# First head pair of an attention and mixture-of-experts kernel: operands placed by engine copies in the place of DMA moves

**Profile.** How to read it: one execution, slowest core, us unless ns; L and a number is a source line. 1 busy time by engine, 2 the same in 40 slices (tenths; PEclk the granted TensorE clock), 3 DMA queues, 4 the chain that set the end, 5 groups by cost and what they waited for, 6 DMA issues and landing times.

```text
span 505.2 us, 8872 instructions
## 1 busy us (share of the span) xinstructions
PE 473.0 (94%) x2988; PEld 355.5 (70%) x2989; DVE 337.8 (67%) x794; ACT 269.8 (53%) x550; POOL 40.7 (8%) x58
## 2 busy tenths in 40 slices
PE   5499899999999999999999967999999999999994
PEld 2176566767667666675666635998989898989893
DVE  2077577767768777779777584858586776768641
ACT  2067466665666656665666442737364554647330
POOL 7100000000000000000022040010100000010101
PEclk9989899999999999999999979999999999999998
DMA  5858355595566759735624227375755748393300
GB/s 135 191 121 199 70 127 125 171 215 161 124 148 189 169 131 325 183 129 121 189 102 147 91 85 273 114 272 195 249 205 208 250 153 307 109 346 105 144 1 28
DMA packets 59213, 83.44 MB, mean 165 GB/s; under 512 B 29936, under 2 KB 32752, under 8 KB 59185
## 3 DMA queue, kind: packets, MB, share of 16 engines
q1 hardware_dynamic: 56624, 75.55, 51.8%
q0 software_dynamic: 2560, 7.52, 4.3%
HBM read 47.24 MB, written 16.81 MB: 127 GB/s over the span
## 4 chain that ended last, share of the span: by engine, by line
PE 82%; DVE 6%; SPq 4%; DMA 4%; issue 1%; POOL 1%; ACT 1%; POOLq 0%; DVEq 0%; ACTq 0%
PE score_ps L1021 18%; PE score_ps L1036 18%; PE score_ps L878 14%; PE pv_ps L906 13%; PE pT_ps L891 10%; DMA hi_mask<-mask_rows 2%; SPq L264 2%; PE prep_ps L848 2%; PE prep_ps L918 2%; PE prep_ps L838 2%; DVE negmax L618 2%; PE pT_ps L1006 1%; PE prep_ps L919 1%; SPq L268 1%; DVE probsT L632 1%
## 5 line engine op out<-in xcount | busy, mean ns | idle before, releaser
L618 DVE TENSOR_REDUCE negmax<-score_ps 128x1 f32<-128x768 f32 x96 | 91.8, 956 | 61.0 <-PE score_ps L878 57.8
L466 ACT ACTIVATE probs<-score_ps,exp_bias,exp_scale 128x768 f32<-128x768 f32 x96 | 95.3, 992 | 10.6 <-DVE exp_bias L622 4.5
L478 ACT ACTIVATE probsT<-pT_ps 128x384 f32<-128x384 f32 x96 | 47.0, 490 | 84.5 <-PE pT_ps L891 83.4
L906 PE MATMUL pv_ps<-probsT,v_in 128*64 128x384 f32 x384 | 82.5, 511 | 0.7 <-ACT xT_half L486 0.7
L891 PE MATMUL pT_ps<-ident,probs 128*128 128x128 f32 x576 | 79.4, 274 | 2.4 <-DVE probsT L632 2.3
L891 PEld LDWEIGHTS pT_ps<-ident,probs 128*128 128x128 f32 x576 | 68.8, 142 | 8.0 <-issue 5.0
L878 PE MATMUL score_ps<-hi_mask 128*128 128x384 f32 x192 | 60.4, 396 | 9.1 <-POOLq L398 6.7
L878 PEld LDWEIGHTS score_ps<-hi_mask 128*128 128x128 f32 x192 | 29.5, 194 | 54.8 <-issue 54.8
L545 ACT ACTIVATE w_hi<-w_raw 128x512 fp32r<-128x512 f32 x64 | 40.0, 625 | 35.1 <-PE score_ps L1036 35.1
L632 DVE COPY probsT<-pT_ps 128x384 f32<-128x384 f32 x96 | 52.9, 551 | 2.1 <-PE pT_ps L891 2.1
L1036 PE MATMUL score_ps<-w_hi,h_hi 128*128 128x512 f32 x128 | 51.0, 399 | 0.0
(11 more groups left out here) (131 smaller groups left out, 612.8 us busy)
## 6 DMA issues: line engine op xcount, KB each, us to landing
w_raw<-in_moe_w SPq DMA_DIRECT2D x16, 2048.0 KB
dispatch<-zero_row SPq DMA_DIRECT2D x6, 1028.0 KB, 5.5
lo_hi<-low_high SPq DMA_DIRECT2D x15, 384.0 KB, 4.7
lo_hi<-high_low SPq DMA_DIRECT2D x15, 384.0 KB, 6.0
slots<-dispatch SPq DMA_DIRECT2D x8, 514.0 KB, 3.7
q_in<-in_q SPq DMA_DIRECT2D x32, 96.0 KB, 2.6
k_in<-in_k SPq DMA_DIRECT2D x16, 192.0 KB, 3.1
v_in<-in_v SPq DMA_DIRECT2D x8, 384.0 KB, 3.9
```

The costliest lines, as they stand in the source:

```text
L466: act.activation(probs[:, t % NP, :].rearrange("p (a c) -> p a c", a=2), score_ps[t % 2][:, :, 0:HALF], ACT.Exp, bias=exp_bias[:, t:t + 1] ...
L478: act.activation(probsT[:, j // JH, h, JH:J, (j % JH) * P:(j % JH + 1) * P], pT_ps[1][:, 0:HALF].rearrange("p (a c) -> p a c", a=JH), ACT. ...
L618: ve.tensor_reduce(negmax[:, t:t + 1], score_ps[t % 2][:, :, 0:HALF], AX.XY, ALU.max, negate=True).then_inc(s.max_done, 1)
L906: last = pe.matmul(pv_ps[D * h:D * h + D, 0:HALF], v_in[:, par, h, kt, :], probsT[:, half, h, kt, :], start=(kt == 0), stop=(kt == J - 1))
```

**Timings so far.**

| what | value |
| --- | --- |
| time, median of 3 runs (lowest to highest) | 508.27 us (507.28 to 509.91) |
| profiled execution: span from first to last instruction | 505.2 us (its own time is not listed) |
| mean granted TensorE clock over the span | 0.979 |
| TensorE busy | 473.0 us, 94% |
| VectorE busy | 337.8 us, 67% |
| ScalarE busy | 269.8 us, 53% |
| GpSimd busy | 40.7 us, 8% |
| TensorE's share of the chain that ended last | 82% |
| ScalarE copy of 128x384 from PSUM (mean) | 490 ns |
| GpSimd fill of 64x3072 (mean) | 2,652 ns |

**Computes.**

```python
q_bits = (np.einsum('bhsd,dk->bhsk', q, proj) > 0).astype(np.int64)
k_bits = (np.einsum('bhsd,dk->bhsk', k, proj) > 0).astype(np.int64)
q_bucket = np.sum(q_bits * powers, axis=-1)        # powers = 2 ** arange(6)
k_bucket = np.sum(k_bits * powers, axis=-1)
mask = q_bucket[:, :, :, None] == k_bucket[:, :, None, :]
scores = scale * np.matmul(q, k.transpose(0, 1, 3, 2))
scores = np.where(mask, scores, -1000000000.0)
attn = softmax(scores)                             # with + 1e-09 in the divisor
x = np.matmul(attn, v)                             # then [B*S, H*D] = [1536, 512]
...
expert_idx = np.argmax(x @ w_gate, axis=1)
h = np.maximum(np.einsum('ecd,edf->ecf', disp, w1), 0.0)    # capacity slots per expert
y = np.einsum('ecf,efd->ecd', h, w2)
out[i] = gate_w[i] * y[expert_idx[i], pos[i]]
```

**Modification.** Pair 0 has no DMA moves any more. GpSimd copies the high parts that stay on their partitions and ScalarE those that change from one half of the partitions to the other; VectorE copies the low parts. Mask rows are written straight into `hi_mask` by VectorE, four pieces of 12 partitions x 384 for each head. To have the bits of head 1 on partition groups that begin at a multiple of 32, head 1 is hashed a second time into `pv_ps`, with its own projection weights. VectorE does head 0 whole and then head 1; the first score tile waits for head 0 alone and the second for head 1. The load of v for pair 0 is issued before the other work of its queue, and the filler matmuls ahead of the first scores go from 7 to 1. Pairs 1 to 7 keep their moves, with the counts of their waits shifted.

```diff
--- before.py
+++ after.py
@@ -128,13 +128,13 @@
 
         low_high = sb("low_high", [P, 2, S], fp32r, att)
         high_low = sb("high_low", [P, 2, S], fp32r, att)
-        proj_w = sb("proj_w", [P, 32], fp32, att)
+        proj_w = sb("proj_w", [P, 2, 32], fp32, att)
         bits01 = sb("bits01", [P, HALF], fp32, att)
         mask_rows = sb("mask_rows", [P, HALF], fp32r, att)
 
         lo_hi = [sb(f"lo_hi{par}", [P, 2, 2, S], fp32r, att) for par in range(2)]
 
-        assert 16 * J * D + D // 2 + 2 * HALF + 4 * S >= KC * F + FT * DM
+        assert 16 * J * D + D + 2 * HALF + 4 * S >= KC * F + FT * DM
         hi_mask = [sb(f"hi_mask{par}", [P, 2, 2, S], fp32r, att) for par in range(2)]
         v_in = sb("v_in", [P, 2, 2, J, D], fp32, att)
         proj_in = sb("proj_in", [P, 2 * BITS], fp32, att)
...
@@ -258,13 +258,13 @@
                 sp.dma_start(v_in[:, par, :, :, :].rearrange("p h j d -> p h (j d)"),
                              v_pairs[:, bass.ds(2 * i, 2), :]).then_inc(s.v_loaded, 16)
 
-            def move_parts(par, n=8):
-
-                for dst, src in part_moves(par)[0:n]:
+            def move_parts(par):
+
+                for dst, src in part_moves(par):
                     sp.dma_start(dst, src).then_inc(s.parts_moved, 16)
 
-            def move_masks(par, n=8):
-                for dst, src in mask_moves(par)[0:n]:
+            def move_masks(par):
+                for dst, src in mask_moves(par):
                     sp.dma_start(dst, src).then_inc(s.masks_moved, 16)
 
             def prepare(i, par, qk=True):
@@ -274,7 +274,7 @@
                 sp.wait_ge(s.v_loaded, i * 16)
                 sp.wait_ge(s.pv_done, i * 2 - 2)
                 load_v(i, par)
-                sp.wait_ge(s.masks_done, i + 1)
+                sp.wait_ge(s.masks_done, i)
                 move_masks(par)
                 if qk:
                     load_qk(i + 2, par)
@@ -287,12 +287,8 @@
                              zero_row[:, None, 0:DM].broadcast_to([P, FILL_OUT, DM])).then_inc(s.zeroed, 16)
 
 
+            load_v(0, 0)
             sp.wait_ge(s.low_ready, UNITS)
-            move_parts(0, 4)
-            sp.wait_ge(s.rows_zeroed, 1)
-            sp.wait_ge(s.masks_done, 1)
-            move_masks(0, 6)
-            load_v(0, 0)
             load_qk(2, 0)
 
             sp.wait_ge(s.const_v, 1)
@@ -305,7 +301,7 @@
             move_parts(1)
             sp.wait_ge(s.v_loaded, 16)
             load_v(1, 1)
-            sp.wait_ge(s.masks_done, 2)
+            sp.wait_ge(s.masks_done, 1)
             sp.wait_ge(s.rows_zeroed, 2)
             move_masks(1)
             load_qk(3, 1)
...
@@ -387,15 +383,14 @@
                     channel_multiplier=JH).then_inc(s.const_g, 1)
 
 
-            gp.wait_ge(s.low_ready, UNITS)
-            for dst, src in part_moves(0)[4:]:
-                gp.dma_start(dst, src).then_inc(s.first_moved, 16)
-            gp.wait_ge(s.masks_done, 1)
-            for dst, src in mask_moves(0)[6:]:
-                gp.dma_start(dst, src).then_inc(s.first_moved, 16)
-            gp.wait_ge(s.first_moved, 6 * 16)
-            gp.sem_inc(s.parts_moved, 4 * 16)
-            gp.sem_inc(s.masks_moved, 2 * 16)
+
+            gp.wait_ge(s.const_g, 5)
+            gp.wait_ge(s.high_ready, 2)
+            gp.tensor_copy(hi_mask[0][0:D, 0, 0], high_low[0:D, 0].bitcast(fp32)).then_inc(s.high_placed, 1)
+            gp.wait_ge(s.high_ready, UNITS)
+            gp.tensor_copy(hi_mask[0][0:D, 1, 0], low_high[0:D, 1].bitcast(fp32)).then_inc(s.high_placed, 1)
+            gp.tensor_copy(lo_hi[0][0:D, 1, 0], low_high[0:D, 1].bitcast(fp32)).then_inc(s.high_placed, 1)
+            gp.tensor_copy(lo_hi[0][D:P, 0, 1], high_low[D:P, 0].bitcast(fp32)).then_inc(s.high1_kept, 1)
 
             def dispatch_half(u):
                 gp.wait_ge(s.rows_ready, u + 1)
@@ -452,7 +447,13 @@
 
                 x, cols = u // 2, slice(u % 2 * HALF, (u % 2 + 1) * HALF)
                 if u == 0 and bank_ps is prep_ps:
-                    act.wait_ge(s.parts_moved, i * MOVES)
+                    if isinstance(i, int) and i == 1:
+                        act.wait_ge(s.high_placed, 3)
+                        act.wait_ge(s.high1_kept, 1)
+                        act.wait_ge(s.high_shifted, 4)
+                        act.wait_ge(s.low_placed, 4)
+                    else:
+                        act.wait_ge(s.parts_moved, i * MOVES - MOVES)
                     act.wait_ge(s.bits_ps, i)
                 act.wait_ge(s.prep_T, i * UNITS + u + 1)
                 act.activation((high_low, low_high)[x][:, x, cols], bank_ps[:, 0:HALF], ACT.Copy,
@@ -504,6 +505,11 @@
 
             for u in range(UNITS):
                 prep_high(0, u, first_ps[u])
+
+            act.wait_ge(s.high_ready, UNITS)
+            for dst, src in ((lo_hi[0][D:P, 0, 0], high_low[0:D, 0]), (hi_mask[0][0:D, 0, 1], high_low[D:P, 0]),
+                             (hi_mask[0][0:D, 1, 1], low_high[D:P, 1]), (lo_hi[0][0:D, 1, 1], low_high[D:P, 1])):
+                act.activation(dst, src.bitcast(fp32), ACT.Copy).then_inc(s.high_shifted, 1)
             pair(0, 0, prev=False, warm=False)
             pair(1, 1, prev_warm=False)
             with act.Fori(1, PAIRS // 2 - 1) as m:
@@ -588,9 +594,9 @@
             ve.wait_ge(s.vchain, 4)
             ve.tensor_reduce(bit_off[:, 4:5], bit_off[:, 0:4], AX.X, ALU.add)
             for h in range(2):
-                last = ve.tensor_copy(proj_w[D * h:D * h + D, 2 * BITS * h:2 * BITS * h + 2 * BITS],
-                                      proj_in[D * h:D * h + D, :])
-            last.then_inc(s.const_v, 1)
+                ve.tensor_copy(proj_w[D * h:D * h + D, 0, 2 * BITS * h:2 * BITS * h + 2 * BITS],
+                               proj_in[D * h:D * h + D, :])
+            ve.tensor_copy(proj_w[D:P, 1, 0:2 * BITS], proj_in[D:P, :]).then_inc(s.const_v, 1)
 
             def prep_low(i, u, bank_ps):
 
@@ -600,14 +606,42 @@
                                         (high_low, low_high)[x][:, x, cols].bitcast(fp32), ALU.mult,
                                         ALU.subtract).then_inc(s.low_ready, 1)
 
+            def place_low(h):
+
+                ve.wait_ge(s.low_ready, UNITS)
+                own = slice(D * h, D * h + D)
+                for dst, src in ((lo_hi[0][0:D, 0, h], low_high[own, 0]), (lo_hi[0][D:P, 1, h], high_low[own, 1])):
+                    ve.tensor_copy(dst, src.bitcast(fp32)).then_inc(s.low_placed, 1)
+
+            def place_masks(h):
+
+                if h == 0:
+                    ve.wait_ge(s.bits_ps, 1)
+                else:
+                    ve.wait_ge(s.head1_bits, 1)
+                    ve.wait_ge(s.mask_placed, 4)
+                ve.tensor_scalar(bits01[:], (prep_ps, pv_ps)[h][:, 0:HALF], 0.0, bit_off[:, 4:5], ALU.is_gt,
+                                 ALU.subtract).then_inc(s.bits_sbuf, 1)
+                ve.wait_ge(s.bits_sbuf, h + 1)
+                if h == 0:
+                    ve.wait_ge(s.rows_zeroed, 1)
+                for x in range(2):
+                    for half in range(2):
+                        r = 64 * x + 32 * half
+                        ve.tensor_scalar(hi_mask[0][D:D + 2 * BITS, x, h, half * HALF:(half + 1) * HALF],
+                                         bits01[r:r + 2 * BITS, :], (1.0, BIG)[x], None,
+                                         ALU.mult).then_inc(s.mask_placed, 1)
+
             def masks(i, warm=True):
 
+                if not warm:
+                    ve.wait_ge(s.mask_placed, 8)
                 ve.wait_ge(s.bits_ps, i + 1)
                 ve.tensor_scalar(bits01[:], prep_ps[:, 0:HALF], 0.0, bit_off[:, 4:5], ALU.is_gt,
                                  ALU.subtract).then_inc(s.bits_sbuf, 1)
-                ve.wait_ge(s.bits_sbuf, i + 1)
+                ve.wait_ge(s.bits_sbuf, i + 2)
                 if warm:
-                    ve.wait_ge(s.masks_moved, i * MOVES)
+                    ve.wait_ge(s.masks_moved, i * MOVES - MOVES)
                 ve.tensor_scalar(mask_rows[:], bits01[:], mask_scale[:, 0:1], None,
                                  ALU.mult).then_inc(s.masks_done, 1)
 
@@ -645,7 +679,7 @@
                     if t in (2, 5) and route is not None:
                         route(t // 3)
                     if nxt and t == UNITS + 2:
-                        masks(i + 1)
+                        masks(i + 1, warm=not (isinstance(i, int) and i == 0))
                     if prev and t == TILES - 1:
                         tail(i - 1, 0)
                     if prev2 and t == 0:
@@ -740,7 +774,9 @@
 
             for u in range(UNITS):
                 prep_low(0, u, first_ps[u])
-            masks(0, warm=False)
+            for h in range(2):
+                place_low(h)
+                place_masks(h)
             pair(0, 0, prev=False, prev2=False, warm=False)
             pair(1, 1, prev2=False, prev_warm=False)
             ve.wait_ge(s.const_g, 5)
...
@@ -840,22 +876,22 @@
```

(38 more changed lines are left out.)

**Forecast.** The prediction took pair 0's hand-over, through queues and 9.51 us of DMA, to bound the kernel where the change acts. First maximum 8.0 us earlier: 508.3 - 8.0 = 500.3 us, range 497.8 to 503.2.

**After the run.** New time over old: 0.9839, so faster.

| | before | changed |
| --- | --- | --- |
| time, median of 4 runs each | 508.50 us (507.28 to 509.91) | 499.53 us (499.36 to 499.61) |
| ratio, 95% interval | 1 | 0.9839 (0.9814 to 0.9864) |
| span of the profiled execution | 505.2 us | 497.6 us |
| first scores of pair 0 | 25.28 us | 15.45 us |
| VectorE's first maximum | 26.93 us | 18.70 us |

The kernel is 8.97 us faster between the medians. In the two traces the first maximum comes 8.23 us earlier and the first scores of pair 1 8.30 us earlier. The profiled span is 7.6 us shorter: the last scatters of tokens to expert slots took longer in the execution after (a GpSimd scatter 1.50 against 0.96 us, its landing 3.35 against 2.76 us), which the change doesn't touch.

The account below looks back on a forecast made before the run.

Parts of the forecast that it names:

- pair 0's first maximum: VectorE's first maximum on pair 0's scores: moves from 26.93 to about 18.9 us, 8.0 us earlier.
- the hand-over of pair 0: Ahead of pair 0's first scores: said to bound the kernel, from low parts at 10.69 to first scores at 25.28 us.
- a stretch of 9.51 us of DMA: In the chain before pair 0's first scores at 25.28 us: 9.51 us of DMA, ending in the mask moves.
- The sum on VectorE: VectorE's placing for pair 0: 3.94 us per head, 7.9 us for two, about 0.3 us waits, from 10.7 to 18.9 us.
- ScalarE's copies: Pair 0's placing: four copies on ScalarE, beside GpSimd's four and VectorE's work, done by about 14 us.
- The prediction's way to no gain: Pair 0's slow cross-partition GpSimd copies delay VectorE, pair 1's moves collide with loads: 509 us; same 0.06, slower 0.03.
- The second hash: Pair 0's hashing on TensorE: adds eight small matmuls, hidden behind VectorE.
- move up as a block: Pair 1's DMA moves, awaited until 54.17 us: start from pair 0's progress and should come earlier together.
- the queues would be emptier: Pair 1's DMA moves: should run on queues with less in them; no size given.
- a clock that rises later: TensorE after idle time before the first scores: may take back half a microsecond.
- To the end: Behind pair 1's start, TensorE is busy for all 40 us from 60 to 100 us: gain should arrive nearly whole.

**Why the prediction was right.**

**Main cause.** Forecast were pair 0's first maximum (VectorE's first work on a finished tile of scores) 8.0 us earlier, and 500.3 us; it came 8.23 us earlier, and the kernel took 499.53 us against 508.50 us. The kernel is faster since the part moves of pair 0, the 8 DMA moves of its high and low parts with 2.36 MB from one place of SBUF to another, no longer stand ahead of its first scores. The 8 mask moves are the smaller share. With only the parts moved by DMA again (masks on VectorE) the ratio to the kernel before was 0.9986 (0.9962 to 1.001), and the first scores came at 25.06 us against 25.28 us before and 15.45 us in the changed kernel. With only the masks moved by DMA again the ratio was 0.9892 (0.9857 to 0.9928). In pair 1's first scores, which stand 8.30 us earlier in the changed kernel, placing the parts by copies brings 5.16 us by itself, placing the masks by copies 0.54 us by itself, and both together the whole. So the masks' 3.14 us come only when the parts are out of the way: a mask placed early is worth little while the parts are on their way. These are single traces, and their starts differ: the low parts were ready at 10.69 and 10.87 us before and with the masks moved by DMA, and at 11.33 and 11.44 us in the changed kernel and with the parts moved by DMA.

| kernel | first maximum, us | first part move of pair 1, us | first scores of pair 1, us | last scatters begin, us | ratio to before |
| --- | --- | --- | --- | --- | --- |
| before | 26.93 | 34.94 | 54.17 | 300.12 | 1 |
| changed | 18.70 | 26.80 | 45.87 | 291.94 | 0.9839 |
| changed, masks by DMA | 22.18 | 29.97 | 49.01 | 293.44 | 0.9892 |
| changed, parts by DMA | 26.75 | 34.48 | 53.63 | 298.09 | 0.9986 |
| changed, parts by DMA and loads behind them | 25.93 | 33.93 | 53.05 | 297.52 | 0.9922 |
| changed, eight more mask pieces on VectorE | 21.66 | 30.80 | 49.93 | 294.37 | 0.9894 |
| changed, seven fillers | 20.00 | 27.61 | 46.92 | 292.96 | 0.9857 |

**What bounded the kernel.** The prediction named the hand-over of pair 0 to the score products as what bound the kernel, and in its chain of waits a stretch of 9.51 us of DMA that ended in the mask moves. The place was right. The name of that stretch misleads: it is the transfer that landed last, and two mask moves that took 9.4 us to land behind the part moves took 2.0 us without them. With the parts moved by DMA and the loads held back behind them, the DMA engines moved 2.34 MB from 11.5 to 22 us, all but 0.15 MB of it the part moves', busy for 0.95 of the time at 223 GB/s, and the last part landed at 24.2 us. The Trainium skill, in "SBUF — State Buffer", section "Door 1: The DMA port swizzle", puts a transfer of 64 partitions at about 218 GB/s at most, half of what 128 partitions reach. The part moves are all of 64 partitions, and the mean of 223 GB/s lies near that. But several moves were in flight at a time, and from 16 to 18 us the same trace has 320 GB/s, so that this limit is not shown to be what held them; no run here moved them as 128 partitions.

**The sum on VectorE.** Forecast were 3.94 us for each head (two low copies of 0.82, a threshold of 0.62, four mask pieces of 0.42), with the first maximum at 18.9 us; it came at 18.70 us. The hit on the size is partly luck, since errors nearly cancel. The queue began at 11.35 and not at 10.7 us. And its work was shorter: from 11.35 to 18.67 us are 7.3 us in the place of 8.2, with mask pieces of 0.35 us and head 1's copies of 0.56 us. Head 0's copies took 0.67 and 1.07 us. GpSimd ran two copies of 64x768 over them, which took 1.15 and 1.04 us, where its two before took 0.82 us. VectorE and then GpSimd (start us, busy us, instruction):

```profile
11.35 0.67 DVE L614 CAST lo_hi<-low_high 64x768 fp32r<-64x768 f32 x1
12.05 1.07 DVE L614 CAST lo_hi<-high_low 64x768 fp32r<-64x768 f32 x1
15.33 0.56 DVE L614 CAST lo_hi<-low_high 64x768 fp32r<-64x768 f32 x1
```

```profile
10.79 0.82 POOL L391 CAST hi_mask<-low_high 64x768 fp32r<-64x768 f32 x1 [0.39 <-ACT low_high L459]
11.56 1.15 POOL L392 CAST lo_hi<-low_high 64x768 fp32r<-64x768 f32 x1
12.76 1.04 POOL L393 CAST lo_hi<-high_low 64x768 fp32r<-64x768 f32 x1
```

The Trainium skill, in "SBUF — State Buffer", section "Who interferes with whom", says that a VectorE copy that uses both its port pairs and a GpSimd instruction shut each other out, since one of the pairs is shared. The copies of 0.67, 1.07, 1.15 and 1.04 us against 0.56 and 0.82 us agree with it. With the seven fillers put back, and VectorE's program as it is in the changed kernel, the queue began at 10.89 us and ended at 18.58 us: head 0's first copy took 1.04 us there in the place of 0.67. So in that trace a start close to the forecast one ends the queue hardly sooner; the copies that overlap GpSimd's took 2.11 us in the place of 1.64, and head 1's 1.12 in the place of 1.64. That VectorE's queue sets the start is shown: eight more mask pieces in it put the first maximum off by 2.96 us.

**The other engines.** ScalarE's copies ended at 13.9 and GpSimd's at 13.8 us, as forecast (about 14 us). The prediction's way to no gain, copies across partitions on GpSimd that run several times slower than its fill, didn't come: GpSimd's four copies all stay on their partitions and took 0.82 to 1.15 us. How long one across would take on GpSimd no run shows. The second hash, eight matmuls, ended at about 14.2 us, before VectorE came to it at 16.51 us.

**Pair 1.** The forecast that its moves start from pair 0's progress and move up as a block held: from the first part move to pair 1's first scores it took 19.23 us before and 19.07 us after, and between 19.04 and 19.31 us in all the other kernels. That the queues would be emptier for it gave nothing that shows: in the changed kernel's chain SyncE's queue issues one move after another from 26.80 us on, and a mask move lands behind them, 1.97 us before and after.

**The clock.** About half a microsecond was forecast as lost to a clock that rises later, and counted in the range alone. From the first maximum to pair 1's first part move it took 8.10 us at a mean clock of 0.75 from 18.6 to 25.3 us, and 7.61 us at 1.00 with seven fillers: the half microsecond is there. The kernel before took 8.01 us for the same stretch, so that it is no loss against it. Taken over just this stretch, the seven kernels stand in one order: 7.61 us at a mean clock of 1.00 (seven fillers), 7.73 at 0.88 (parts by DMA), 7.79 at 0.86 (masks by DMA), 8.00 at 0.83 (parts by DMA, loads behind), 8.01 at 0.81 (before), 8.10 at 0.79 (changed) and 9.14 at 0.65 (eight more mask pieces). The first and the last of them (busy time of PE, PEld, DVE, ACT, POOL, then clock, DMA share, GB/s):

```profile
20.00:27.61 7.61, 6.40 (x43) 5.22 (x42) 7.43 (x19) 6.49 (x13) 0.00 (x0) 1.00 0.00 0
```

```profile
21.66:30.80 9.14, 8.80 (x40) 7.76 (x41) 7.62 (x19) 6.06 (x12) 0.00 (x0) 0.65 0.01 3
```

**To the end.** Of the 8.30 us, 8.18 us were still there when the last scatters of attention output began. The medians differ by 8.97 us, and the ratio on record makes it 8.2 us, with an interval from 6.9 to 9.5 us; the forecast was 8.0. The way to the end is not one to one for every kernel. In four of the kernels (masks by DMA, parts by DMA, parts by DMA with the loads behind them, eight more mask pieces) the lead over the kernel before grew by 1.5 us from pair 1's first scores to the last scatters (5.16 to 6.68 us with the masks moved by DMA, 0.54 to 2.03 us with the parts). In these four traces TensorE's clock was 1.00 over the 6 us from pair 1's first scores, with 38 matmuls; before, after and with seven fillers it was 0.72 to 0.74, with 30 to 32. Fewer matmuls in the same time agree with the 1.5 us. So the shares read at pair 1's first scores are not quite those of the measured time, and what decided the clock there is open.

**What to carry to other kernels.**

When a chain of waits ends in a small transfer, look at how long the same transfer takes with nothing ahead of it, and at the bytes ahead of it, before putting the time down to it. Ahead of a first product nothing hides the transfers, and engines that stand idle there can place operands: a copy of 64x768 fp32 took 0.56 to 1.15 us, and the engine with the longest queue sets the start. Such a gain reaches the end where all that follows is paced by the work that moved up, give or take what the clock does on the way.

**What the runs showed of the hardware.**

On VectorE a copy of 64x768 fp32 from one half of the partitions to the other cost no more than one in place: 0.56 us both for head 1's low q, which comes from the upper half to the lower, and for its low k, which stays in the upper. On ScalarE, where all four copies cross the halves, one took 0.83 to 0.84 us, and on GpSimd, where all stay in place, 0.82 us where VectorE did not copy beside it.

TensorE's first twelve transposes of 128x128 took 272 or 273 ns each in three of the profiled executions (before, masks by DMA, seven fillers) and 421 ns in the four others. The low parts were ready at 10.69 to 10.87 us in the first three and at 11.33 to 11.55 us in the rest. The granted clock was 1.00 from 7.4 to 10.4 us in all seven, so it doesn't tell the two apart. The changed kernel and the one with seven fillers have the same program up to there and differ, so half a microsecond of this start is a matter of the execution and not of the change. The changed kernel's trace has the later of the two, and for VectorE's queue it was made up: that queue ended at 18.67 us against 18.58 us.
